# Level 5 of a chunked linear attention in one product per chunk and head, with two edits to the order of copies and of a merge's loops

## Chip, cores and metric

One core of one Trainium2 chip. The metric is the device time of one execution in microseconds (us); lower is better. TensorE multiplies, VectorE and ScalarE work on the results, SyncE starts the transfers. fp32 products are recorded in two parts each, so a group of 24 products stands as x48 in the trace.

## What is computed

```python
def _attn_ref(r, k, v, w, u):          # r, k, v, w: (4, 8, 768, 48)
    for t in range(S):
        cur = np.einsum('bhd,bhe->bhde', u[None] * kt, vt)
        y[:, :, t] = np.einsum('bhd,bhde->bhe', rt, state + cur)
        state = wt[:, :, :, None] * state + np.einsum('bhd,bhe->bhde', kt, vt)

x = attn_out.transpose(0, 2, 1, 3).reshape(3072, 384)
x = _moe_ref(x, phi, w1, w2)           # soft routing: 8 experts, 4 slots each
h = np.maximum(x @ w_in, 0.0)
return (h * h @ w_out)                 # 384 -> 2048 -> 384
```

A decayed outer-product state runs along 768 positions for each of 32 heads; a soft mixture of experts and a squared-ReLU block follow. The change lies in the attention alone.

## The kernel before

The attention treats four heads in a round, 8 rounds in all. The heads of a round are two pairs, s = 0 and 1; in a pair, head h = 0 sits on partitions 0 to 47 and h = 1 on 64 to 111. The 768 positions are 12 chunks of C = 64 (PER = 6 is the number of 128-position blocks, SUB = 32 half a chunk).

Inside a chunk the matrix aa (64 x 64 for each chunk and head) says how much position j gives to position t. It is built in six levels. Level lv treats blocks of 2^lv positions: what the left block of a neighbouring pair gives to the right one. For a level TensorE multiplies the scaled `k` by the scaled `r` of all chunks into the PSUM tile `lbank` (`level`, L482, L493 and L509), VectorE multiplies `rk` by the decay of the level (`update`, L1087), and writes the entries that belong to the level over those in `aa` through a mask (`merge`, a predicated copy, L1109). Levels 1 to 3 use one product for both heads of a chunk; ScalarE first spreads the right blocks of `r` of the two heads over a tile `wide` with zeros beside them (`widen`, L855). Level 0 and level 4 have 24 products with 64 columns of weights, one for each chunk and head. Level 5 joins the two halves of a chunk: rows 0 to 31 of a chunk, columns 32 to 63. It has 12 products (L493), one for a head and a block of two neighbouring chunks, with 96 columns of weights and 64 moving columns, of which only the parts for one and the same chunk are used. VectorE has no merge for it: ScalarE copies the two used parts to `aa` (`top_level_out`, L865), for each pair in two instructions.

The rest of a round: `turn_input` (L433) transposes the inputs of the next round to `tbank`, and ScalarE copies them out (`input_out`, L796, to `wl`, `rt`, `rk`). `turn_k` (L446) transposes the finished `k` of the last round, ScalarE copies it to `k_tok` (`k_out`, L826), `k_times_v` (L463) makes one outer product for each chunk, `kv_out` (L834) copies it, and a scan on VectorE (L1116) runs over the chunks. `y_near` (L526) multiplies `aa` by `v`, `y_far` (L542) `rk` by the scanned state, and `y_to_x` (L872) copies the result. All of that of round rd is done in the first half of round rd + 1, or in its course, between the levels of the new round.

Every engine works through its own list in the order in which the code issues it, and waits on counters of the others. So the order of each list is written by hand: TensorE's in the loop over rounds ("level(rd, 0, 0), turn_k(rd - 1, 0), level(rd, 1, 0), turn_k(rd - 1, 1), level(rd, 0, 1), ..."), ScalarE's in `for rd in range(ROUNDS)` of its block, VectorE's at the end of its block. The waits that matter here:

```python
if lv == 0: ... pe.wait_ge(top_out[s], 2 * rd)         # level 0 of the next round reuses lbank
if use >= 2: pe.wait_ge(t_evac, t_out[use - 2])        # a transpose reuses one of two tbanks
pe.wait_ge(widened[s], ...)                            # levels 1 to 3 need their wide
act.wait_ge(level_mm[s], 6 * (rd + 1))                 # top_level_out needs level 5
dve.wait_ge(level_mm[s], 6 * rd + lv + 1)              # update and merge need their level
```

After the attention come the routing and the experts (some 56 us) and then, from 310 us on, the two products of the last block (L748, L758 to L760).

Of the kernel before, what the change touches and what calls it, by code (L numbers as in the profile page):

```python
# [13 lines left out]
def fused_kernel(nc, r, k, v, w, u, phi, w1, w2, w_in, w_out, out, debug=None):  # L14
    B, H, S, D = r.shape
    P = 128
    C = 64
    SUB = 32
    NC = S // C
    PER = S // P  # L20
    LEVELS = 6
    ROUNDS = B * H // 4
    HB = 64
# [9 lines left out]
    NB = 2 * PER  # L33
# [27 lines left out]
    with ctx:  # L61
# [29 lines left out]
        masks = sb("masks", [P, 5, C], I32)  # L91
# [75 lines left out]
        lbank = [pb(f"lbank{s}", 1024) for s in range(2)]  # L167
# [17 lines left out]
        level_mm = sem2("level_mm")  # L185
# [81 lines left out]
        def level_view(ap, m):  # L267
            return ap.rearrange("p n (b two m) -> p (n b) two m", two=2, m=m)
# [144 lines left out]
        def _(pe):  # L413
# [53 lines left out]
            def level(rd, s, lv):  # L467
                m = 1 << lv
                if lv == 0:
                    pe.wait_ge(t_evac, t_out[t_use[rd, s, 1, 1]])  # L470
                    if rd > 0:
                        pe.wait_ge(top_out[s], 2 * rd)
                else:
                    pe.wait_ge(merged[s], 5 * rd + lv)
                    pe.wait_ge(updated[s], 6 * rd + lv)
                src = rt[s] if lv == 0 else rk[rd % 3][s]
                if lv in WIDE:
                    pe.wait_ge(widened[s], 2 * (len(WIDE) * rd + WIDE.index(lv) + 1))
                    for c in range(NC):
                        i, par = divmod(c, 2)  # L480
                        dst = lbank[s][C * par:C * par + C, 0:2 * PER * SUB].rearrange("p (h x) -> p h x", h=2)
                        last = nc.tensor.matmul(dst[:, :, SUB * i:SUB * i + SUB], src[:, 1, C * c:C * c + C],  # L482
                                                wide[s][:, :, SUB * c:SUB * c + SUB], start=True, stop=True)
                    last.then_inc(level_mm[s], 1)
                    return
                if lv == LEVELS - 1:
                    for i in range(PER):
                        t0 = P * i
                        for h in range(2):
                            a, b = HB * h, HB * h + HB  # L490
                            at = 512 + (PER * h + i - PER) * C
                            mov = src[a:b, 0, t0:t0 + P].rearrange("p (c two m) -> p c two m", two=2, m=m)[:, :, 1, :]
                            last = nc.tensor.matmul(lbank[s][0:C + SUB, at:at + C].rearrange("p (c m) -> p c m", m=m),  # L493
                                                    src[a:b, 1, t0:t0 + C + SUB], mov, start=True, stop=True)
                    last.then_inc(level_mm[s], 1)
                    return
                for c in range(NC):
                    i, par = divmod(c, 2)
                    t0 = C * c
                    for h in range(2):  # L500
                        a, b = HB * h, HB * h + HB
                        width = SUB if lv else C
                        at = 512 + (PER * h + i - PER) * width
                        dst = lbank[s][C * par:C * par + C, at:at + width]
                        mov = src[a:b, 0, t0:t0 + C]
                        if lv:
                            dst = dst.rearrange("p (n m) -> p n m", m=m)
                            mov = mov.rearrange("p (n two m) -> p n two m", two=2, m=m)[:, :, 1, :]
                        last = nc.tensor.matmul(dst, src[a:b, 1, t0:t0 + C], mov, start=True, stop=True)  # L509
                last.then_inc(level_mm[s], 1)  # L510

            def y_near(rd, s):
# [44 lines left out]
            for rd in range(ROUNDS):  # L557
                late = rd > 0
# [66 lines left out]
            for half in range(2):  # L625
                for kb in range(KB):
                    for b in range(B):
                        last = nc.tensor.matmul(bank[4 + half][SL * b:SL * b + SL, 0:384], phi_sb[:, kb, :],
                                                xt_view(2 * (KB * b + kb) + half), start=(kb == 0), stop=(kb == KB - 1))
# [4 lines left out]
            for half in range(2):  # L634
                for i in range(GT):
                    c = GT * half + i
                    last = nc.tensor.transpose(bank[half][:, i * P:(i + 1) * P], lt[:, c * P:(c + 1) * P], ident[:])
# [8 lines left out]
            for half in range(2):  # L646
                src = dd[:, GT * half:GT * half + GT].rearrange("p c b n -> p (c b n)")
                last = nc.tensor.matmul(bank[4 + half][:, 0:384], ones[:], src, start=True, stop=True)
# [144 lines left out]
        def _(act):  # L793
# [51 lines left out]
            def widen(rd, s, lv):  # L845

                m = 1 << lv
                act.wait_ge(updated[s], 6 * rd + lv)
                if lv > WIDE[0]:
                    act.wait_ge(level_mm[s], 6 * rd + lv)  # L850
                elif rd > 0:
                    act.wait_ge(level_mm[s], 6 * (rd - 1) + WIDE[-1] + 1)
                for h, (a, b) in enumerate(HEADS):
                    right = rk[rd % 3][s][a:b, 0, :].rearrange("p (n two m) -> p n two m", two=2, m=m)[:, :, 1, :]
                    nc.scalar.activation(wide[s][a:b, h, :].rearrange("p (n m) -> p n m", m=m), right, ACT.Copy)\  # L855
                        .then_inc(widened[s], 1)

            def top_level_out(rd, s):

                act.wait_ge(level_mm[s], 6 * (rd + 1))  # L860
                for par in range(2):
                    rows = slice(C * par, C * par + SUB)
                    src = lbank[s][rows, 512 - PER * C:512 + PER * C].rearrange("p (n c t) -> p n c t", c=2, t=SUB)
                    src = src[:, :, par, :]
                    nc.scalar.activation(aa[rd % 2][s][rows, :, SUB:C], src, ACT.Copy).then_inc(top_out[s], 1)  # L865

            def y_to_x(rd, s):
# [24 lines left out]
            for rd in range(ROUNDS):  # L892
                ahead = rd < ROUNDS - 1
                late = rd > 0
                if late:
                    k_out(rd - 1, 0)
                if late:
                    k_out(rd - 1, 1)
                def next_out(first, count):
                    if ahead:  # L900
                        inputs_out(rd + 1, first, count)

                if late:
                    kv_out(rd - 1, 0)
                widen(rd, 0, 2)
                if late:
                    kv_out(rd - 1, 1)
                next_out(0, 1)
                widen(rd, 1, 2)
                next_out(1, 2)  # L910
                widen(rd, 0, 3)
                next_out(3, 2)
                widen(rd, 1, 3)
                next_out(5, 1)
                if late:
                    y_to_x(rd - 1, 0)
                next_out(6, 1)
                for s in range(2):
                    spread_w(rd, s)
                next_out(7, 2)  # L920
                next_out(9, 1)
                top_level_out(rd, 0)
                if late:
                    y_to_x(rd - 1, 1)
                next_out(10, 2)
                if ahead:
                    widen(rd + 1, 0, 1)
                top_level_out(rd, 1)
                if ahead:
                    widen(rd + 1, 1, 1)  # L930
            for s in range(2):
                k_out(ROUNDS - 1, s)

# [97 lines left out]
        def _(dve):  # L1031
# [58 lines left out]
            def merge(rd, s, lv):  # L1090

                dve.wait_ge(level_mm[s], 6 * rd + lv + 1)
                if lv:
                    dve.wait_ge(merged[s], 5 * rd + lv)
                elif rd > 1:
                    dve.wait_ge(near_mm[s], rd - 1)
                width = SUB if lv else C
                at = 0 if lv in WIDE else 512 - PER * width
                data = lbank[s][:, at:at + NB * width].rearrange("p (n t) -> p n t", t=width)
                dst = aa[rd % 2][s][:]  # L1100
                mask = masks[:, lv].unsqueeze(1)
                if lv:
                    dst = level_view(dst, 1 << lv)[:, :, 1, :].rearrange("p (n b) m -> p n b m", n=NB)
                    data = data.rearrange("p n (b m) -> p n b m", m=1 << lv)
                    mask = masks[:, lv].rearrange("p (b two m) -> p b two m", two=2, m=1 << lv)[:, :, 1, :].unsqueeze(1)
                    mask = mask.to_broadcast([P, NB, C >> (lv + 1), 1 << lv])
                else:
                    mask = mask.to_broadcast([P, NB, C])
                nc.vector.copy_predicated(dst, mask, data).then_inc(merged[s], 1)  # L1109
# [183 lines left out]
```

## Time and profile before

| what | value |
|---|---|
| median of 3 runs | 537.76 us (533.3 to 538.28) |
| profiled execution | 541.06 us |
| its span, first to last instruction | 539.1 us |
| mean granted clock of TensorE | 0.984 |
| TensorE: products, weight loads | 7516 and 7516; products busy 487.9 us (91%) |
| VectorE | 334.0 us (62%), 583 instructions |
| ScalarE | 333.9 us (62%), 689 instructions |

Times in rows are us from the start of the span. PE is TensorE (PEld its weight loads), DVE is VectorE, ACT is ScalarE. A bracket at the end of a row says how long the engine sat idle before it and who ended that; "issue" means nothing that the profile shows.

### The profile page before, as it was taken

The numbers are of one execution on the slowest core, as the hardware profiler recorded it, in microseconds if no ns is written. First come the engines' busy times: TensorE is split into PE (matmuls) and PEld (weight loads), VectorE is DVE, ScalarE is ACT, GpSimd is POOL, SyncE is SP. The second block draws the span as 40 slices with busy tenths as digits, with TensorE's granted clock in tenths as the row PEclk, the third lists the DMA queues.
The fourth block names the chain that finished last, engine by engine and source line by source line (L and its number), as shares of the span: only waits on it lengthen the run. The fifth ranks groups of instructions, "written<-read, shape, count | busy, mean of one in ns | idle before, by whom it ended". The sixth has DMA issues, their size and how long they took to land.

```text
span 539.1 us, 18119 instructions
## 1 busy us (share of the span) xinstructions
PE 487.9 (91%) x7516; PEld 432.1 (80%) x7516; DVE 334.0 (62%) x583; ACT 333.9 (62%) x689; POOL 13.7 (3%) x21
## 2 busy tenths in 40 slices
PE   5688989798989898788889899999999999999996
PEld 3576878687878786777435489999999999999996
DVE  8687888788888787743441286555555555555552
ACT  5677786778787777453222376666566656665663
POOL 9000000000000000000000000000000000000000
PEclk9888999999999999979999999999999999999999
DMA  8785375757363614764999430101010101010101
GB/s 166 135 171 117 69 180 110 179 114 127 60 125 64 119 26 139 212 208 136 316 399 373 144 117 1 45 1 45 0 46 1 44 0 44 0 44 1 45 0 44
DMA packets 129385, 56.19 MB, mean 104 GB/s; under 512 B 103328, under 2 KB 128928, under 8 KB 128928
## 3 DMA queue, kind: packets, MB, share of 16 engines
q1 hardware_dynamic: 126112, 54.53, 38.6%
q8 instruction: 57, 0.93, 0.7%
q10 hardware_dynamic: 3200, 0.59, 0.6%
q14 instruction: 16, 0.13, 0.1%
HBM read 50.38 MB, written 4.72 MB: 102 GB/s over the span
## 4 chain that ended last, share of the span: by engine, by line
PE 71%; ACT 11%; SPq 6%; issue 5%; DVE 4%; DMA 2%; ACTq 0%; DVEq 0%
PE bank L758 13%; PE bank L760 12%; PE bank L759 12%; PE lbank L482 5%; ACT wide L855 5%; PE ybank L526 4%; PE bank L748 4%; PE ybank L542 4%; PE tbank L433 4%; SPq L282 3%; SPq L374 2%; PE lbank L509 2%; PE lbank L493 2%; DMA w_hi<-in_moe_w_dram 2%; ACT aa L865 1%
## 5 line engine op out<-in xcount | busy, mean ns | idle before, releaser
L758 PE MATMUL bank<-wo_high,h_high 128*128 128x384 f32 x384 | 128.8, 335 | 1.4 <-DVE h_low L1253 1.2
L759 PE MATMUL bank<-wo_low,h_high 128*128 128x384 f32 x384 | 128.4, 334 | 0.0
L760 PE MATMUL bank<-wo_high,h_low 128*128 128x384 f32 x384 | 128.4, 334 | 0.0
L999 ACT ACTIVATE h_relu<-bank 128x384 f32<-128x384 f32 x128 | 63.0, 492 | 72.7 <-PE bank L748 72.4
L1251 DVE CAST h_high<-h_sq 128x384 fp32r<-128x384 f32 x128 | 46.0, 359 | 95.1 <-PE bank L760 86.3
L1087 DVE TENSOR_TENSOR rk<-rk,wl 112x768 f32<-112x768 f32 x80 | 76.5, 956 | 40.6 <-PE lbank L482 22.4
L1253 DVE TENSOR_TENSOR h_low<-h_sq,h_high 128x384 fp32r<-128x384 f32 x128 | 71.5, 559 | 4.4
L758 PEld LDWEIGHTS bank<-wo_high,h_high 128*128 128x128 f32 x384 | 72.1, 188 | 2.6 <-issue 2.2
L759 PEld LDWEIGHTS bank<-wo_low,h_high 128*128 128x128 f32 x384 | 72.1, 188 | 0.0
L760 PEld LDWEIGHTS bank<-wo_high,h_low 128*128 128x128 f32 x384 | 72.1, 188 | 0.0
L1003 ACT ACTIVATE h_sq<-h_relu 128x384 f32<-128x384 f32 x128 | 67.4, 527 | 4.1
L1109 DVE COPY_PREDICATED aa<-masks,lbank 128x384 f32<-128x384 int32 (+1 forms) x80 | 59.8, 748 | 3.2 <-PE lbank L509 3.2
L433 PE MATMUL tbank<-ident,nat 128*112 128x128 f32 x288 | 48.7, 299 | 6.8 <-DMA nat<-in_w_dram 2.3
L855 ACT ACTIVATE wide<-rk 48x384 f32<-48x384 f32 x96 | 51.2, 533 | 5.8 <-DVE rk L1087 3.8
L482 PE MATMUL lbank<-wide,rk 128*64 128x64 f32 x1152 | 46.3, 232 | 8.7 <-ACT wide L855 6.8
L482 PEld LDWEIGHTS lbank<-wide,rk 128*64 128x64 f32 x1152 | 39.8, 143 | 16.9 <-issue 13.2
L433 PEld LDWEIGHTS tbank<-ident,nat 128*112 128x112 f32 x288 | 31.5, 141 | 13.8 <-issue 4.5
L748 PE MATMUL bank<-c_st,m_st 128*128 (+1 forms) x126 | 42.2, 335 | 0.0
L526 PE MATMUL ybank<-v_tok,aa 64*64 64x48 f32 x768 | 25.9, 219 | 0.2 <-issue 0.2
L526 PEld LDWEIGHTS ybank<-v_tok,aa 64*64 64x64 f32 x768 | 24.0, 135 | 1.1 <-issue 0.6
L872 ACT ACTIVATE xs<-ybank 128x288 f32<-128x288 f32 x32 | 11.4, 408 | 20.8 <-PE ybank L542 20.8
L796 ACT ACTIVATE rt<-tbank 112x384 f32<-112x384 f32 x32 | 16.9, 528 | 11.5 <-PE tbank L433 11.4
(127 smaller groups left out, 547.6 us busy)
## 6 DMA issues: line engine op xcount, KB each, us to landing
w_sb<-in_moe_w_dram SPq DMA_DIRECT2D x32, 384.0 KB, 4.1
w_hi<-in_moe_w_dram SPq DMA_DIRECT2D x16, 384.0 KB, 9.2
v_tok<-in_v_dram SPq DMA_DIRECT2D x32, 144.0 KB, 3.1
w_lo<-in_moe_w_dram SPq DMA_DIRECT2D x1, 4608.0 KB, 16.4
out_dram<-o_sb SPq DMA_DIRECT2D x8, 576.0 KB, 3.0
nat<-in_r_dram SPq DMA_DIRECT2D x62, 72.0 KB, 2.5
nat<-in_k_dram SPq DMA_DIRECT2D x62, 72.0 KB, 2.6
nat<-in_w_dram SPq DMA_DIRECT2D x60, 72.0 KB, 2.6
```

The costliest lines, as they stand in the source:

```text
L433: last = nc.tensor.transpose(bank[0:TOK, g * P:(g + 1) * P], nat[s][:, x, at:at + TOK], ident[:])
L482: last = nc.tensor.matmul(dst[:, :, SUB * i:SUB * i + SUB], src[:, 1, C * c:C * c + C], wide[s][:, :, SUB * c:SUB * c + SUB], start=True, ...
L526: last = nc.tensor.matmul(ybank[rows, at:at + D], aa[rd % 2][s][rows, PER * h + i, :], v_tok[s][rd % (1 + s)][rows, i, h, :], start=(i == ...
L748: nc.tensor.matmul(h_bank[fb % 2][:, 0:GT * P], m_st[:, fb * P:(fb + 1) * P], c_st[:, bass.ds(g * (GT * P), GT * P)], start=True, stop=Tru ...
L758: nc.tensor.matmul(acc, hi, wo_high[:, fb, :], start=(fb == 0), stop=False)
L759: nc.tensor.matmul(acc, hi, wo_low[:, fb, :], start=False, stop=False)
L760: last = nc.tensor.matmul(acc, lo, wo_high[:, fb, :], start=False, stop=(fb == NF - 1))
L855: nc.scalar.activation(wide[s][a:b, h, :].rearrange("p (n m) -> p n m", m=m), right, ACT.Copy)\
L999: nc.scalar.activation(h_relu[fb % 2][:], h_bank[fb % 2][:, 0:GT * P], ACT.Relu).then_inc(relu_done, 1)
L1003: nc.scalar.activation(h_sq[fb % 2][:], h_relu[fb % 2][:], ACT.Square).then_inc(sq_done, 1)
L1087: nc.vector.tensor_tensor(scaled_half(rk[rd % 3][s], m), scaled_half(rk[rd % 3][s] if lv else rt[s], m), by, ALU.mult).then_inc(updated[s], 1)
L1253: nc.vector.tensor_tensor(h_low[i][:], h_sq[i][:], h_high[i][:].bitcast(F32), ALU.subtract)\
```

## The change

Three edits. `level` loses its branch for level 5: this level now goes through the loop over all 12 chunks and both heads, with 32 columns of weights and 32 moving columns for each product (24 products in place of 12), and `top_level_out` reads a dense area of `lbank`. In ScalarE's list the top level of pair 1 is copied ahead of `widen` of pair 0 for the next round, and `widen` of pair 1 comes in the next round between the `k_out` of pair 0 and that of pair 1. And the merge of level 1 walks its elements in another order: inside the 12 blocks the two neighbours are the outer loop and the 16 places 4 elements apart the inner one, on all three operands.

```diff
@@ TensorE, level
-                if lv == LEVELS - 1:
-                    for i in range(PER):
-                        t0 = P * i
-                        for h in range(2):
-                            a, b = HB * h, HB * h + HB
-                            at = 512 + (PER * h + i - PER) * C
-                            mov = src[a:b, 0, t0:t0 + P].rearrange("p (c two m) -> p c two m", two=2, m=m)[:, :, 1, :]
-                            last = nc.tensor.matmul(lbank[s][0:C + SUB, at:at + C].rearrange("p (c m) -> p c m", m=m),
-                                                    src[a:b, 1, t0:t0 + C + SUB], mov, start=True, stop=True)
-                    last.then_inc(level_mm[s], 1)
-                    return
                 for c in range(NC):
                     i, par = divmod(c, 2)
                     t0 = C * c
+                    rows = C if lv < 5 else SUB
...
-                        dst = lbank[s][C * par:C * par + C, at:at + width]
+                        dst = lbank[s][C * par:C * par + rows, at:at + width]
...
-                        last = nc.tensor.matmul(dst, src[a:b, 1, t0:t0 + C], mov, start=True, stop=True)
+                        last = nc.tensor.matmul(dst, src[a:b, 1, t0:t0 + rows], mov, start=True, stop=True)
@@ ScalarE, top_level_out
-                    src = lbank[s][rows, 512 - PER * C:512 + PER * C].rearrange("p (n c t) -> p n c t", c=2, t=SUB)
-                    src = src[:, :, par, :]
+                    src = lbank[s][rows, 512 - PER * SUB:512 + PER * SUB].rearrange("p (n t) -> p n t", t=SUB)
@@ ScalarE, order
                 if late:
                     k_out(rd - 1, 0)
-                if late:
+                    widen(rd, 1, 1)
                     k_out(rd - 1, 1)
...
+                top_level_out(rd, 1)
                 if ahead:
                     widen(rd + 1, 0, 1)
-                top_level_out(rd, 1)
-                if ahead:
-                    widen(rd + 1, 1, 1)
@@ VectorE, merge
-                    dst = level_view(dst, 1 << lv)[:, :, 1, :].rearrange("p (n b) m -> p n b m", n=NB)
-                    data = data.rearrange("p n (b m) -> p n b m", m=1 << lv)
...
+                    order = "p n m b" if lv == 1 else "p n b m"
+                    dst = dst.rearrange("p n (b two m) -> p n b two m", two=2, m=1 << lv)[:, :, :, 1, :]
+                    dst = dst.rearrange("p n b m -> " + order)
+                    data = data.rearrange("p n (b m) -> " + order, m=1 << lv)
```

ScalarE's list from the end of round 0 to the start of round 1, before (L796 is `input_out`, L855 `widen`, L865 `top_level_out`, L826 `k_out`, L834 `kv_out`; the number at the end of `rk` and `aa` is the pair):

```order
L796 ACTIVATE rk_1<-tbank 112x384
L855 ACTIVATE wide<-rk_0 48x384 x2
L865 ACTIVATE aa_1<-lbank 32x12x32 x2
L855 ACTIVATE wide<-rk_1 48x384 x2
L826 ACTIVATE k_tok<-tbank 128x336 x4
L834 ACTIVATE kv<-ybank 112x288
```

The same place now (L786 is `input_out`, L845 `widen`, L854 `top_level_out`, L816 `k_out`, L824 `kv_out`):

```order
L786 ACTIVATE rk_1<-tbank 112x384
L854 ACTIVATE aa_1<-lbank 32x12x32 x2
L845 ACTIVATE wide<-rk_0 48x384 x2
L816 ACTIVATE k_tok<-tbank 128x336 x2
L845 ACTIVATE wide<-rk_1 48x384 x2
L816 ACTIVATE k_tok<-tbank 128x336 x2
L824 ACTIVATE kv<-ybank 112x288
```

The copy to `aa_1` is the first of the turn now, and the copy of `rk_1` to `wide` stands between the two copies to `k_tok` of pair 0 and the two of pair 1.

TensorE's list at the end of a round, before:

```order
L493 MATMUL lbank<-rk_0 96x64 x12
L542 MATMUL ybank<-kv,rk_1 64x48 x24
L433 MATMUL tbank<-ident,nat 112x128 x6
L493 MATMUL lbank<-rk_1 96x64 x12
L509 MATMUL lbank<-rt 64x64 x24
```

The same place now (L499 is the loop of `level`, L532 `y_far`):

```order
L499 MATMUL lbank<-rk_0 32x32 x24
L532 MATMUL ybank<-kv,rk_1 64x48 x24
L433 MATMUL tbank<-ident,nat 112x128 x6
L499 MATMUL lbank<-rk_1 32x32 x24
L499 MATMUL lbank<-rt 64x64 x24
```

The places are the same, and only the shape and the number of the level-5 products differ. VectorE's list has the same instructions at the same places; the merge of level 1 has the shape 128x12x2x16 where it had 128x192x2.

## Rows read from the trace of the kernel before

**Rows 1.** Busy time by stretch: PE, PEld, DVE, ACT, POOL, then clock, DMA share, GB/s.
```profile
149.00:176.00 27.00, 24.43 (x712) 21.17 (x711) 22.55 (x32) 21.03 (x46) 0.00 (x0) 1.00 0.51 95
...
230.00:254.00 24.00, 20.57 (x388) 18.47 (x388) 9.85 (x15) 11.85 (x28) 0.00 (x0) 0.88 0.52 155
```

**Rows 2.** The chain that ended last, 144 to 170 us: start, us, what.
```profile
146.18 1.17 PE lbank L493 x24
147.35 1.22 PE ybank L542 x48
...
155.12 0.85 PE lbank L482 x24
155.97 0.69 PE ybank L463 x44
...
168.44 0.83 PE lbank L509 x48
```

**Rows 3.** ScalarE's timeline, 150 to 162 us: start, us, engine, line, operation.
```profile
150.43 1.14 ACT L855 ACTIVATE wide<-rk 48x384 f32<-48x384 f32 x2
151.59 0.99 ACT L865 ACTIVATE aa<-lbank 32x384 f32<-32x384 f32 x2
152.60 1.13 ACT L855 ACTIVATE wide<-rk 48x384 f32<-48x384 f32 x2
...
154.87 0.79 ACT L826 ACTIVATE k_tok<-tbank 128x336 f32<-128x336 f32 x2 [0.31 <-PE tbank L446]
156.69 0.76 ACT L834 ACTIVATE kv<-ybank 112x288 f32<-112x288 f32 x2 [1.03 <-PE ybank L463]
```

**Rows 4.** TensorE's timeline, 152 to 156 us.
```profile
152.72 0.93 PE L509 MATMUL lbank<-rt 64*64 64x64 f32 x48 [0.65 <-ACT aa L865]
154.35 0.77 PE L446 MATMUL tbank<-ident,rk 112*128 112x112 f32 x6 [0.70 <-ACT k_tok L826]
155.05 0.92 PE L482 MATMUL lbank<-wide,rk 128*64 128x64 f32 x24
155.90 0.74 PE L463 MATMUL ybank<-v_tok,k_tok 64*48 64x48 f32 x44
```

**Rows 5.** VectorE's timeline, 150 to 162 us (the merges are of level 0, 1, 2).
```profile
150.54 0.96 DVE L1087 TENSOR_TENSOR rk<-rk,wl 112x768 f32<-112x768 f32 x1 [0.66 <-PE lbank L493]
...
152.28 1.02 DVE L1109 COPY_PREDICATED aa<-masks,lbank 128x768 f32<-128x768 int32 x1
...
156.89 1.02 DVE L1109 COPY_PREDICATED aa<-masks,lbank 128x384 f32<-128x384 int32 x1
...
161.51 0.58 DVE L1109 COPY_PREDICATED aa<-masks,lbank 128x384 f32<-128x384 int32 x1
```

**Rows 6.** TensorE's timeline: the first turn, a stop, and the last level 5.
```profile
42.46 0.93 PE L509 MATMUL lbank<-rt 64*64 64x64 f32 x48 [1.20 <-ACT aa L865]
44.11 1.06 PE L446 MATMUL tbank<-ident,rk 112*128 112x112 f32 x6 [0.72 <-ACT k_tok L826]
45.10 1.55 PE L482 MATMUL lbank<-wide,rk 128*64 128x64 f32 x24
46.58 1.20 PE L463 MATMUL ybank<-v_tok,k_tok 64*48 64x48 f32 x44
...
104.65 0.66 PE L463 MATMUL ybank<-v_tok,k_tok 64*48 64x48 f32 x38 [1.04 <-issue]
...
229.84 2.18 PE L493 MATMUL lbank<-rk 64*96 64x64 f32 x24
```

**Rows 7.** Groups of VectorE's instructions: busy us, mean ns.
```profile
L1182 DVE TENSOR_REDUCE small<-bank 128x32 f32<-128x384 f32 x2 | 1.0, 554 | 0.2 <-PE bank L648 0.2
L1171 DVE TENSOR_REDUCE small<-bank 128x12 f32<-128x384 f32 x2 | 1.0, 548 | 0.0
...
L1040 DVE MEMSET w_scan<- 128x48 f32 x2 | 0.2, 98 | 0.0
```

**Rows 8.** VectorE's timeline in the last turn, level 1.
```profile
213.66 0.99 DVE L1109 COPY_PREDICATED aa<-masks,lbank 128x384 f32<-128x384 int32 x1
```

More of the change, by code:

```diff
@@ L1102, in merge @@
                 if lv:
-                    dst = level_view(dst, 1 << lv)[:, :, 1, :].rearrange("p (n b) m -> p n b m", n=NB)
-                    data = data.rearrange("p n (b m) -> p n b m", m=1 << lv)
-                    mask = masks[:, lv].rearrange("p (b two m) -> p b two m", two=2, m=1 << lv)[:, :, 1, :].unsqueeze(1)
-                    mask = mask.to_broadcast([P, NB, C >> (lv + 1), 1 << lv])
+                    order = "p n m b" if lv == 1 else "p n b m"
+                    dst = dst.rearrange("p n (b two m) -> p n b two m", two=2, m=1 << lv)[:, :, :, 1, :]
+                    dst = dst.rearrange("p n b m -> " + order)
+                    data = data.rearrange("p n (b m) -> " + order, m=1 << lv)
+                    mask = masks[:, lv].rearrange("p (b two m) -> p b two m", two=2, m=1 << lv)[:, :, 1, :]
+                    mask = mask.rearrange("p b m -> " + order.replace(" n", "")).unsqueeze(1)
+                    mask = mask.to_broadcast([P, NB] + ([2, C // 4] if lv == 1 else [C >> (lv + 1), 1 << lv]))
                 else:
```

## The prediction

> **What bounds the kernel now.** I read the busy time by stretch first. In a round TensorE has 24.4 of 27 us, VectorE 22.6 and ScalarE 21.0 [rows 1]: no engine fills a round, so the gaps must be found, and whoever waits for whom sets the 27 us. The change doesn't touch the last block, from 310 us on, nor the 56 us of routing and experts before it. All that can move is the attention part, up to about 254 us, and what it gains arrives whole at the end, since the later transfers are started by signals of the stages before them, not by a clock.
>
> Second, the chain that ended last, over one round. It is on TensorE from about 163 to 148.6 us of the round before, through the level-5 product of pair 0 and the far product [rows 2]. There ScalarE takes over: copies of `rt` and `rk`, then `widen` of pair 0, the top level of pair 1, `widen` of pair 1, `k_tok`. I call this the turn. Third, ScalarE's timeline: from 150.4 to 154.9 it runs without a gap; then it waits 0.31 and 1.03 us for TensorE [rows 3]. Fourth, TensorE's: in the turn it waits 0.65 us for the top-level copy (L865) and 0.70 us for `k_tok` (L826) [rows 4]. So two engines wait for each other in turns, and the order of ScalarE's queue decides how long.
>
> **ScalarE's order.** Nothing is added or removed: two `widen` copies (1.13 us) pass behind the two `k_tok` copies of pair 0, and the top-level copy of pair 1 (0.99 us) passes ahead of `widen` of pair 0. I wrote out the turn with the rows' own durations. The last `rk` copy ends at 150.56, or 150.06 if the far product came 0.5 us earlier (below). Then:
> - top level 150.06 to 151.05. TensorE, which needs it for level 0 of pair 1, is through its transposes at 150.9: its wait of 0.65 us shrinks to about 0.1.
> - `widen` of pair 0 to 152.2, `k_tok` of pair 0 to 153.0. The transposes of pair 1 need the first half, at 152.65, and end at 153.45, where before they ended at 155.12. Level 1 of pair 0 starts there: 1.67 us earlier, 0.5 of it from the earlier start and 1.17 from the order.
> - `widen` of pair 1 to 154.15, its `k_tok` to 154.95. TensorE does level 1 of pair 0 (0.85) and the first k-by-v product (0.69) [rows 2] until 155.0, so ScalarE's copy of `kv`, before at 156.69 behind a wait of 1.03, starts at 155.0. Level 1 of pair 1 needs the moved `widen` at 155.0: it is hidden by 0.8 us. The two waits of ScalarE, 1.34 us [rows 3], are nearly gone, which is the most that the order can give before ScalarE itself is full.
>
> What is late next: ScalarE, then gapless from 148.1 to about 163, so `widen` of level 3, after which TensorE leads again, comes as much earlier and no more. VectorE must keep up: it does level 1 of pair 0 from 154.3 instead of 156.0 and, with shorter merges, its level-2 update of pair 0 ends about 2 us earlier. If the merges stay as long as they are, it would delay the rest by some 0.3 us a turn. I take 1.2 us a turn for the order.
>
> **Level 5.** Per round and pair 12 products with 96 columns of weights, recorded as 24, become 24 products with 32 columns, recorded as 48. The old group takes 1.17 us [rows 2]. No 64x32 weights are in the trace. The nearest rows: 48 records with 64 columns of weights and 32 moving, level 4, 0.83 us on the chain (17.3 ns each); 44 records with 48 columns, the k-by-v product, 0.69 (15.7 ns each) [rows 2]. Sixteen columns fewer give 1.6 ns; another sixteen would give 14.1 ns, times 48 = 0.68. Bounds: 0.83 (nothing for fewer columns) and 0.42 (in proportion to the columns). I take 0.67, a gain of 0.50 us, kept between 0.34 and 0.75. Only pair 0's counts in a turn: it stands ahead of the far product, on the chain. Pair 1's ends before ScalarE is through with `rk`, and VectorE waits 0.66 us for it [rows 5], which then has slack. The new shape is weighed against a rule: TensorE starts records 17 ns apart at level 4 [rows 2]. The Trainium skill, TensorE: Matmul & The Clock Gate, section "Wait — 56ns, not 53.3ns?", says that start-to-start never drops below about 25 ns. By that rule 48 records would take 1.2 us and the gain would be gone; this trace disagrees with it for products on different parts of the array.
>
> **The level-1 merge.** The diff also turns its loops: rows of 2 neighbours become rows of 16 with a step of 4 elements. Now it costs 1.02 us for 384 elements, where level 2, rows of 4, costs 0.58 for as many, and level 0 1.02 for 768 [rows 5]. So short rows cost, and 0.57 is what rows of 16 should take. Reads from PSUM with a step of 32 elements cost nothing (554 against 548 ns), nor do VectorE's writes with a step of 12: 98 ns for 48 [rows 7]. But lines touched fit as well: twice as many 4-element lines, twice the time. By that reading 384 separate lines would cost 0.58 + 288 x 4.6 ns (0.44 us over 96 more lines) = 1.9 us. Both ends stay: 0.57 and 1.9. I take 0.57, because the plain strided write shows no such price. On the chain it is worth little, as VectorE is behind ScalarE in rounds 1 to 6; in the last, where VectorE runs gapless through merges, scan and update at 211 to 216 [rows 8], it gives 2 x 0.44.
>
> The Trainium skill, Advanced Engine Details and Errata, section "SBUF Cachelines", says that one access per 16-byte line pays a penalty. It would speak for the second reading; no row here has this operation with such a step.
>
> **The sum.** Seven turns. The first has longer waits (1.20 us for the top level, and 0.72) [rows 6]; the same working gives about 2.4. Five at 0.5 + 1.2 = 1.7 give 8.5. The last gives 1.7 + 0.3 of the merges, 2.0. In the last round both level-5 groups are on the chain, 1.17 and, at half clock, 2.18 [rows 6]: 0.5 + 0.9 = 1.4. After the first turn TensorE ran at half clock (level 1 took 1.55 and k-by-v 1.20 against 0.92 and 0.74 [rows 4, 6]), right behind its waits; that they shrink may save this 1.4: half of it, 0.7. Against it: 768 more instructions on TensorE's 15,032. It now stops some times with nothing to wait for, 1.04 us at 104.65 [rows 6], ten such stops of 6.7 us in all up to 254 us. I take off 1.0, an estimate. Sum: 2.4 + 8.5 + 2.0 + 1.4 + 0.7 - 1.0 = 14.0 us. The profiled execution took 541.06, so 527; the three runs have a median of 537.76, 3.3 lower, and I put the forecast there: 523.8, say 524.
>
> **Rivals.**
> - *Level 5 is no shorter* (floor of 25 ns, or a change of tile shape that drains the array). Against: level 4, which has as many products. The gain loses 8 x 0.5 + 0.9 = 4.9: 9 us, 529.
> - *The merge pays by line*, 1.9 us. VectorE has then 2 x 0.9 more between level 1 and `widen` of level 3 and eats the turn's gain, 1.7 down to about 0.2. Left: 7 x 0.2 + 1.4, 3 us: 535.
> - *The turn gives nothing*: TensorE's waits are only renamed, since ScalarE has the same work. Against: ScalarE's 1.34 us of waiting. Left 8 x 0.5 + 0.9, 5 us: 533.
> - *Slower: the clock.* TensorE fell to half clock at 230 to 254 (mean 0.88) [rows 1] and at 44. Shorter level-5 products leave it less to do in the same time. If it fell (from 2.4 to 1.2 GHz) in every turn, the products that follow it, 0.77 of transposes, 2 x 0.85 of level 1 and 2 x 0.69 of k-by-v [rows 2, 4], together 3.85 us, would take twice as long, 8 x 3.85 - 14 = 17 us would be lost: 555. It decides from 1.75 us of chain work at half clock per round. Against: rounds 2 to 6 run at 1.00 with all their waits, and the waits become shorter.
>
> **How the numbers follow.** Forecast 0.62 (own range 520 to 529), level 5 no shorter 0.12, merge by line 0.12, turn gives nothing 0.09, clock 0.05. The range of 8 in 10 is 518 to 533: below 524 by 0.75 us level-5 gain, the clock and no stops (about 3) and the spread of the runs before; above up to the third rival. About 1%, 5.4 us, is what a measurement tells from no change. Faster: 0.62 + 0.12 + 0.05 (part of the third) = 0.79; within 1%: 0.16; slower 0.05.
>
> **What would show it.** In the profile after: the level-5 groups take 0.67 us; TensorE's wait for L865's successor falls from 0.65 to 0.1; level 1 of pair 0 begins about 5.5 us after the far product ends, not 6.5; the round is near 25 us; level-1 merges take 0.57. Wrong if ScalarE still waits over 1 us a turn, if a merge of level 1 takes over 1.02 us, or if the round stays at 26.7 us.

## The result and the profile after

The changed kernel takes 547.21 us (median of 4 runs, 545.01 to 548.24) against 538.02 for the kernel before (4 runs): 2.0% slower, ratio 1.020 with a 95% interval from 1.0159 to 1.0241. The prediction was 524 and faster. The profiled execution took 546.41 us with a span of 544.6 (before 541.06 and 539.1). In a second, slower state of the chip an execution takes over 1.5% longer than the fastest of its kernel; the ratios leave those runs out, the medians don't, and the two can differ by up to 3 us.

Busy time by stretch, as [rows 1]:

```profile
149.00:176.00 27.00, 22.66 (x707) 19.50 (x698) 23.52 (x30) 20.42 (x45) 0.00 (x0) 1.00 0.48 90
```

TensorE has 1.8 us less to do in 27 us, VectorE 1.0 more, although its stretch holds two instructions fewer. So two things are to be looked for: what keeps TensorE idle, and what makes VectorE slow. TensorE's timeline over a turn, as [rows 4]:

```profile
148.10 0.62 PE L499 MATMUL lbank<-rk 64*32 64x32 f32 x48
148.65 0.73 PE L532 MATMUL ybank<-kv,rk 64*64 64x48 f32 x24
149.97 0.73 PE L532 MATMUL ybank<-kv,rk 64*64 64x48 f32 x24 [0.59 <-issue]
150.64 0.87 PE L433 MATMUL tbank<-ident,nat 128*112 128x128 f32 x6
151.44 0.62 PE L499 MATMUL lbank<-rk 64*32 64x32 f32 x48
151.99 0.93 PE L499 MATMUL lbank<-rt 64*64 64x64 f32 x48
153.95 0.77 PE L446 MATMUL tbank<-ident,rk 112*128 112x112 f32 x6 [1.04 <-issue]
154.65 0.93 PE L499 MATMUL lbank<-rt 64*64 64x64 f32 x48
...
156.23 0.92 PE L482 MATMUL lbank<-wide,rk 128*64 128x64 f32 x24
...
158.04 0.29 PE L463 MATMUL ybank<-v_tok,k_tok 64*48 64x48 f32 x3 [0.27 <-issue]
...
165.74 0.92 PE L482 MATMUL lbank<-wide,rk 128*64 128x64 f32 x24 [1.40 <-ACT wide L845]
```

The waits for ScalarE in the turn (0.65 and 0.70) are gone. In their place stand stops "<-issue", waits for nothing that the profile shows: twenty of 15.3 us in all up to 260 us, where the kernel before has ten of 6.7 (the one at the very start, 1.5 and 1.6 us, left out of both here and below). The level-5 group takes 0.55 us to the next group's start (1.17 before). And level 1 to level 3 take longer: ahead of level 3 TensorE waits 1.40 us for `widen` (L845). VectorE's timeline says why, as [rows 5]:

```profile
157.20 0.96 DVE L1074 TENSOR_TENSOR rk<-rk,wl 112x768 f32<-112x768 f32 x1 [0.53 <-PE lbank L482]
158.07 1.90 DVE L1099 COPY_PREDICATED aa<-masks,lbank 128x384 f32<-128x384 int32 x1
159.57 1.19 DVE L1074 TENSOR_TENSOR rk<-rk,wl 112x768 f32<-112x768 f32 x1
160.66 1.89 DVE L1099 COPY_PREDICATED aa<-masks,lbank 128x384 f32<-128x384 int32 x1
162.16 1.49 DVE L1106 TENSOR_TENSOR_SCAN kv<-w_scan,kv 112x576 f32<-112x576 f32 x1
```

The same instructions in the kernel before:

```profile
156.89 1.02 DVE L1109 COPY_PREDICATED aa<-masks,lbank 128x384 f32<-128x384 int32 x1
157.70 1.00 DVE L1087 TENSOR_TENSOR rk<-rk,wl 112x768 f32<-112x768 f32 x1
158.61 1.02 DVE L1109 COPY_PREDICATED aa<-masks,lbank 128x384 f32<-128x384 int32 x1
159.42 1.33 DVE L1116 TENSOR_TENSOR_SCAN kv<-w_scan,kv 112x576 f32<-112x576 f32 x1
160.66 0.94 DVE L1087 TENSOR_TENSOR rk<-rk,wl 112x768 f32<-112x768 f32 x1
```

The level-1 merge takes 1.90 us where it took 1.02, and the record of the update behind it 1.19 in place of 1.00. The records overlap, so the loss is counted from start to start: from the first merge to the update behind the scan 5.48 us (158.07 to 163.55) in place of 3.77, 1.71 more a round. VectorE runs without a gap from 157.2 to 168, and ScalarE, which had no gap there before, now waits for it 1.10 us:

```profile
164.53 1.07 ACT L845 ACTIVATE wide<-rk 48x384 f32<-48x384 f32 x2 [1.10 <-DVE rk L1074]
```

The page's account of TensorE's instruction transfers:

```profile
q8 instruction: 61, 1.00, 0.7%
```

61 packets of 16 KB; the kernel before has 57, and the run `dense` below, with 4096 instructions more, 74. That is some 240 instructions to a packet, an estimate.

The stops of the kernel before lie at a regular distance too. Between the starts of two stops in a row TensorE has 125, 376, 1875, 251, 373, 377, 252 and 126 product records (85.2 to 228.6 us), within 1% of 1, 3, 15, 2, 3, 3, 2 and 1 times 125.5. The same holds in the changed kernel and in every run below that has stops between 10 and 240 us. So the stops belong to a fixed block of TensorE's list: 125 records with as many weight loads are 250 instructions, and the block is of 256 where no waits stand between them (see `dense64`).

### The profile page after: what moved, and what is told of

The parts are those of the page before. It is cut to its first block, busy times and chain, and to the rows that moved or that the text cites. A ratio compares the mean times of both kernels' runs of the same rounds, so it can differ in the third digit from the quotient of the medians.

```text
span 544.6 us, 18887 instructions
## 1 busy us (share of the span) xinstructions
PE 484.4 (89%) x7900; PEld 427.1 (78%) x7900; DVE 346.7 (64%) x583; ACT 334.0 (61%) x689; POOL 13.7 (3%) x21
## 4 chain that ended last, share of the span: by engine, by line
PE 71%; DVE 10%; issue 8%; ACT 4%; SPq 2%; DMA 2%; ACTq 1%; DVEq 0%
PE bank L748 12%; PE bank L749 12%; PE bank L750 12%; PE lbank L499 5%; PE ybank L516 5%; PE lbank L482 4%; PE bank L738 4%; PE tbank L433 4%; PE ybank L532 4%; DVE rk L1074 3%; DVE aa L1099 2%; SPq L374 2%; PE tbank L446 2%; DVE kv L1106 2%; PE bank L594 2%
## 5 line engine op out<-in xcount | busy, mean ns | idle before, releaser
L1074 DVE TENSOR_TENSOR rk<-rk,wl 112x768 f32<-112x768 f32 x80 | 78.0, 975 | 26.9 <-PE lbank L482 13.8
L1099 DVE COPY_PREDICATED aa<-masks,lbank 128x384 f32<-128x384 int32 (+1 forms) x80 | 73.5, 920 | 7.0 <-PE lbank L499 7.0
L845 ACT ACTIVATE wide<-rk 48x384 f32<-48x384 f32 x96 | 51.1, 533 | 15.9 <-DVE rk L1074 13.9
L516 PE MATMUL ybank<-v_tok,aa 64*64 64x48 f32 x768 | 27.1, 224 | 0.3 <-issue 0.3
L499 PEld LDWEIGHTS lbank<-rk 64*32 64x32 f32 (+1 forms) x1536 | 21.2, 121 | 7.5 <-issue 5.3
L499 PE MATMUL lbank<-rk 64*32 64x32 f32 (+1 forms) x1536 | 24.7, 208 | 2.1 <-DVE aa L1099 1.6
```

Of the source, the lines that this page charges most:

```text
L499: last = nc.tensor.matmul(dst, src[a:b, 1, t0:t0 + rows], mov, start=True, stop=True)
L1074: nc.vector.tensor_tensor(scaled_half(rk[rd % 3][s], m), scaled_half(rk[rd % 3][s] if lv else rt[s], m), by, ALU.mult).then_inc(updated[s], 1)
```

## Experiments: the three parts

Each part of the change was put alone into the kernel before (the hunks of the diff above), and the first two together. First theory (S): a stop comes where TensorE uses up its instructions faster than they arrive, and the level-5 edit, with 768 more, pays for that. Rival (M): only the merge is to blame.

**Level 5 alone**

> The kernel before with the level-5 edit alone (24 products of 32 columns, dense top level). Theory S (TensorE's instructions arrive in blocks of 256, one in about 4 us at the soonest, and 768 more of them cost up to 3 blocks or 12 us of stops): the stops ascribed to issue grow from 6.7 us in ten to over 10 us, and the time is 0 to 6 us above the kernel before although each level-5 group falls from 1.17 to about 0.55 us. Theory M (only the merge is to blame, the level-5 edit gains as predicted): 4 to 6 us faster than before, with stops as before.

Measured: 544.79 us against 537.31 (17 runs of before), ratio 1.0143 (1.0103 to 1.0183): 7.5 us slower. Stops: sixteen, 15.0 us. Theory M is out. Theory S has the stops right, but the time is above its 0 to 6 us. One turn of it reads as the changed kernel's does, a stop behind the short group and one 256 instructions later:

```profile
146.78 0.62 PE L499 MATMUL lbank<-rk 64*32 64x32 f32 x48
147.33 0.73 PE L532 MATMUL ybank<-kv,rk 64*64 64x48 f32 x24
148.66 0.73 PE L532 MATMUL ybank<-kv,rk 64*64 64x48 f32 x24 [0.59 <-issue]
...
152.63 0.77 PE L446 MATMUL tbank<-ident,rk 112*128 112x112 f32 x6 [1.04 <-issue]
```

**ScalarE's order alone**

> The kernel before with ScalarE's new order alone. The prediction's working for the turn gives 1.2 us in each of seven turns, 8 us faster (530). Theory S: the turn holds 250 instructions of TensorE in about 4 us already, so shorter waits turn into stops in part, and the gain is 2 to 6 us.

Measured: 530.89 us, ratio 0.9865 (0.9821 to 0.991): 6.4 us faster, just above theory S's 2 to 6 and below the 8 of the prediction's working. This is the version that beats both kernels. Its turn on ScalarE:

```profile
148.11 0.99 ACT L865 ACTIVATE aa<-lbank 32x384 f32<-32x384 f32 x2
149.12 1.16 ACT L855 ACTIVATE wide<-rk 48x384 f32<-48x384 f32 x2
150.31 0.79 ACT L826 ACTIVATE k_tok<-tbank 128x336 f32<-128x336 f32 x2
151.12 1.14 ACT L855 ACTIVATE wide<-rk 48x384 f32<-48x384 f32 x2
152.28 0.79 ACT L826 ACTIVATE k_tok<-tbank 128x336 f32<-128x336 f32 x2
153.24 0.76 ACT L834 ACTIVATE kv<-ybank 112x288 f32<-112x288 f32 x2 [0.16 <-PE ybank L463]
```

Of 1.34 us of ScalarE's waiting [rows 3] 0.16 is left, and TensorE's wait for the top level is gone; the one for `k_tok` shrank to 0.40. The turn works as it was written out in the prediction.

**The merge alone**

> The kernel before with the new loops of the level-1 merge alone. Theory M: 16 merges of 1.9 us in place of 1.0, two in each round, which VectorE has no room for between level 1 and level 3: 1.0 to 1.8 us a round, 8 to 13 us slower. Rival (ScalarE and TensorE cover it, the loss after came from stops alone): within 3 us of before.

Measured: 545.24 us, ratio 1.0151 (1.0112 to 1.019): 7.9 us slower, without a rise of the stops (five, 4.9 us). The loss is VectorE's, as theory M has it, just under its 8 to 13. Of the 1.71 us that VectorE has more in a round, some 1.0 reaches the time.

**Level 5 and order, with the old merge**

> The changed kernel with the old loops of the merge: level 5 and ScalarE's order. The prediction without its merge term gives 12 to 13 us faster than before. Theory S: the stops of the changed kernel (14.7 us against 6.7) stay and take most of it, so 2 to 7 us faster. Theory M alone: 12 us or more faster.

Measured: 538.15 us, ratio 1.0027 (0.9983 to 1.0071): no gain, less than any of the three expectations. Stops: sixteen, 16.1 us. The parts add up by the medians: 7.5 - 6.4 = 1.1 for these two (0.8 measured), with 7.9 for the merge 9.0 (9.2 measured).

## Experiments: what the merge pays for

The merges of level 1 got another form in each round:

```diff
+                if lv == 1 and rd > 0:      # round: destination, mask, data stepped?
+                    step = {1: (1, 1, 1), 2: (1, 0, 0), 3: (0, 1, 0), 4: (0, 0, 1), 5: (1, 0, 1),
+                            6: (2, 0, 0), 7: (1, 1, 0)}[rd]
+                    dst, mask, data = dsts[step[0]], ms[step[1]], ds[step[2]]
```

> The kernel before, in which each round's level-1 merge reads and writes other elements, 384 each time: round 0 the old loops; 1 the new ones; 2 only the destination stepped by 4 elements (mask and data dense); 3 only the mask stepped; 4 only the data in lbank; 5 destination and data; 6 destination stepped by 2; 7 destination and mask. What it writes is therefore not what the algorithm wants in rounds 2 to 7. Line theory (the destination in SBUF is paid by its 4-element lines, 4.6 ns each): rounds 1, 2, 5 and 7 1.9 us, 3 and 4 0.57, 6 (192 lines) 1.0. Mask theory: 1, 3 and 7 1.9 us, the others 0.57. Data theory (PSUM): 1, 4 and 5 1.9 us.

Measured: 540.86 us in one run.

The merges of rounds 2, 3, 4 and 6 (VectorE's timeline):

```profile
74.23 1.89 DVE L1136 COPY_PREDICATED aa<-masks,lbank 128x384 f32<-128x384 int32 x1
...
102.38 0.87 DVE L1136 COPY_PREDICATED aa<-masks,lbank 128x384 f32<-128x384 int32 x1
...
130.04 0.59 DVE L1136 COPY_PREDICATED aa<-masks,lbank 128x384 f32<-128x384 int32 x1
...
184.77 1.02 DVE L1136 COPY_PREDICATED aa<-masks,lbank 128x384 f32<-128x384 int32 x1
```

Destination alone: 1.89, and 1.86 to 1.89 wherever it is stepped by 4. Data in PSUM alone: 0.59, free. Destination stepped by 2: 1.02, as with the old rows of two. So the destination is paid by how often it goes on to another line of 4 elements: 96 times within 0.58 us, 192 in 1.02, 384 in 1.89 (192 lines, each touched twice), 4.6 ns for each more. The mask alone costs 0.87, which no theory had: a smaller price of its own, hidden behind the destination's.

## Experiments: what the extra instructions cost

**A tiny product ahead of each product of level 5**

```diff
                         for h in range(2):
...
+                            nc.tensor.matmul(lbank[s][0:SUB, at:at + 1], src[a:b, 1, t0:t0 + SUB],
+                                             src[a:b, 0, t0:t0 + 1], start=True, stop=True)
```

> The kernel before with one more tiny product (32 columns of weights, one moving column, overwritten at once) ahead of each of the 12 products of level 5: 768 more instructions on TensorE, as many as the level-5 edit adds, and no group shortened. Theory S: stops ascribed to issue rise from 6.7 to over 12 us and the time by 6 to 11 us, to 544 to 548. Rival (the instructions cost only their own time, 24 records of about 12 ns in each pair-0 group): 2 us, 540.

Measured: 648.97 us, 113 more than the kernel before, with no stop before 314 us and three of 2.8 us in all. Both theories miss, for a reason that the rows show:

```profile
197.36 0.22 PE L492 MATMUL lbank<-rk 64*32 64x1 f32 x2
197.51 0.38 PE L495 MATMUL lbank<-rk 64*96 64x64 f32 x2
197.82 0.22 PE L492 MATMUL lbank<-rk 64*32 64x1 f32 x2
```

A tiny product and a real one take 0.46 us in turns. The same instructions in two blocks:

```diff
+                    for i in range(PER):
+                        for h in range(2):
+                            nc.tensor.matmul(lbank[s][0:SUB, at:at + 1], ...)   # all 12 first
                     for i in range(PER):
```

> The same 12 tiny products a group as in the run with a tiny one ahead of each product of level 5, but all 12 ahead of the 12: the same 768 instructions, and one more change of array shape a group in place of 24. If the change of shape is what cost 112 us there (24 changes at 0.18 us, 4.3 us a group), this kernel loses nearly all of it: a group costs about 0.3 + 0.2 us more than 1.17, and the time is 545 to 552 with the stops. If the tiny products themselves are slow, it stays above 600.

Measured: 547.04 us, ratio 1.0191 (1.0133 to 1.0249). The tiny group takes 0.47 us (0.04 a product) and the real one its 1.17 (0.10 a product), so the alternation was the cost: (0.455 - 0.04 - 0.10) / 2 = 0.16 us for a change between 32 and 96 columns of weights. The tiny product also writes the column of `lbank` that the next real one overwrites, and no run has the one without the other. But the way back, to a tiny product that writes another column, costs more (0.31 - 0.10 = 0.21 us) than the way there (0.15 - 0.04 = 0.11). Both groups of a round became 0.47 us longer (16 x 0.47 = 7.5 us, all of it if it lies on the chain), which leaves little for stops, and the profile has only four, 4.1 us.

**The same number where TensorE waits anyway**

```diff
+                if late:
+                    for n in range(6):
+                        for a in (0, C):
+                            for q in (0, C):
+                                nc.tensor.matmul(ybank[q:q + C, 480 + 8 * a:481 + 8 * a], ident[a:a + C, 0:C],
+                                                 ones[a:a + C, 0:1], start=True, stop=True)
                 level(rd, 1, 0)
```

> The kernel before with 24 more products of 64 columns of weights and one moving column in each of rounds 1 to 7, written to an unused part of ybank, ahead of level 0 of pair 1, where TensorE waits 0.65 us for the top-level copy anyway: 672 more instructions, nearly as many as the level-5 edit adds, in the array shape of their neighbours and with their own time (24 x 31 ns, about 0.7 us) mostly hidden. Theory S: the stops ascribed to issue rise from 6.7 us to 11 or more and the time by 3 to 9 us. Rival (instructions cost only their own uncovered time): at most 1.5 us.

Measured: 541.1 us, ratio 1.0074 (1.0043 to 1.0105): 4.1 us slower, and stops of 7.5 us, not 11. The time is within theory S's 3 to 9, the stops are not. Its products took 0.93 us where 0.65 was free, so some 2 us are their own, and 2 more stay open. The number of instructions alone does not make stops; theory S in its first form, "768 more of them cost up to 3 blocks", falls. What is left is the rate: in `filler_block` level 5 uses 96 instructions in 1.64 us (17 ns each), in the level-5 edit 96 in 0.55 (5.7 ns each).

**The rate itself**

Two blocks of products were added to the kernel before, one behind the attention and one ahead of the last block:

```diff
+            def dense(b0, b1, count):
+                for n in range(count):
+                    a, q = C * (n % 2), C * (n // 2 % 2)
+                    nc.tensor.matmul((b0, b1)[n % 2][q:q + C, 0:1], ident[a:a + C, 0:C], ones[a:a + C, 0:1],
+                                     start=True, stop=True)
```

> The kernel before with two blocks of 512 tiny products (64 columns of weights, one moving column, unused banks; 2048 instructions each): one right after the attention, where transfers of the experts' weights run, one ahead of the last block, where hardly any run. Theory S (TensorE's instructions arrive in blocks of 256, one in about 4 us at the soonest): each block of 2048 takes about 8 x 4 = 32 us, with stops ascribed to issue every 256 instructions, and the kernel takes some 60 us more. Rival (TensorE is fed as fast as it can start them, 17 ns for a weight load and a product, as at level 4): 18 us each without stops, 36 us more.

Measured: 602.81 us in one run beside 536.84, 66 more; the blocks took 30.3 and 29.0 us. Near theory S, but the granted clock fell to 0.50 within them, and then 128 records take 3.5 to 3.6 us by themselves. The verdict was left to 64 moving columns (`0:C` for `0:1`):

> As the run with two dense blocks, but 384 products each with 64 moving columns (1536 instructions), so that TensorE is as busy as at level 0, where 48 records take 0.83 us at 2.4 GHz. In the run before, the clock fell to half within the blocks, and then a pair of weight load and product took 28 ns by itself, which hid the rate at which instructions come; only the first 256 instructions at full clock showed it, used up in 2.04 us and followed by a stop of 1.70. Theory S: where the clock stays full, every 256 instructions (128 records) take 3.5 to 4 us, 2.2 us of work and a stop of 1.3 to 1.8. Rival: 2.2 us per 256 without stops, 13 us a block.

Measured: 581.02 us beside 541.7, one run each. The second block:

```profile
327.07 2.10 PE L624 MATMUL bank<-ones,ident 64*64 64x64 f32 x128 [0.53 <-ACT m_st L1002]
331.07 2.10 PE L624 MATMUL bank<-ones,ident 64*64 64x64 f32 x128 [1.91 <-issue]
334.53 2.10 PE L624 MATMUL bank<-ones,ident 64*64 64x64 f32 x128 [1.36 <-issue]
337.99 2.10 PE L624 MATMUL bank<-ones,ident 64*64 64x64 f32 x128 [1.36 <-issue]
341.45 2.10 PE L624 MATMUL bank<-ones,ident 64*64 64x64 f32 x128 [1.36 <-issue]
345.18 2.09 PE L624 MATMUL bank<-ones,ident 64*64 64x64 f32 x128 [1.64 <-issue]
```

At a clock of 1.00 every 128 product records with their 128 weight loads take 2.1 us of work and then comes a stop, from start to start 3.46 to 4.00 us. So TensorE's instructions come at 256 in 3.5 to 4 us, 13.5 to 15.6 ns each, here with few transfers running, 28 GB/s at 331 to 348 us (in the block behind the attention the first stop was 4.38 us). Inside the attention, beside its transfers, two stops that are one block apart start 3.38 to 5.24 us apart in the changed kernel, 4.14 in the middle of eleven. Now the turn of the changed kernel can be counted: between the stops that end at 149.97 and 153.95 lie 24 + 6 + 48 + 48 = 126 records and as many loads, 252 instructions in 3.98 us. TensorE works 2.9 us of them.

**Fewer products at the old count**

Two kernels with level-5 edit, new order and old merge leave work out: one the products of head 1 in level 4, the other every second block of level 5.

```diff
-                    for h in range(2):
+                    for h in range(1 if lv == 4 else 2):
```

> Level-5 edit and new order with the old merge, but of level 4 only the 12 products of head 0 in each group, so the second head's are left out: TensorE has as many instructions as before the change. Against 538.15 for the same kernel with all products: the products left out are worth at most 16 x 0.42 = 6.6 us. Theory S: the stops also fall from 16 to about 8 us, so 523 to 526. Rival (stops have nothing to do with the count): 531.5 or above.

Measured: 527.49 us, ratio 0.9821 (0.9773 to 0.987), stops 10.5 us, and the time just above theory S's 523 to 526, well below the rival's 531.5. By the ratios 11 us less than with all products, of which their own time is 6.6 at most.

```diff
                         a, b = HB * h, HB * h + HB
+                        if lv == 5 and i % 2:
+                            continue
```

> Level-5 edit and new order with the old merge, but of level 5 only every second block, so 12 of the 24 products of 32 columns are left out in each group. TensorE has exactly the instruction count of before, in the new array shape. Theory S, refined (a stop comes where 256 instructions are used up in less than about 4 us, whatever they are): the group takes some 0.28 us in place of 1.17 with no more instructions, the stops fall from 16 us towards those of the new order alone (8 to 11), and the time is 524 to 529, against 538.2 with all 24 and 530.9 for the order alone. Rival (the stops come with the 64x32 shape, not with the count): stops stay near 16 us and the time near 534 or above.

Measured: 528.89 us (5 runs, 528.16 to 535.65), ratio 0.9804 (0.9747 to 0.9862). The 192 products left out are worth 16 x 0.28 = 4.4 us by their own time, and the kernel is 12 us below the one with all 24 by the ratios (9.3 by the medians). So the new shape with the old number of instructions costs nothing that the time shows. The profiled execution is the slowest of the five, 535.65, and has 16.4 us of stops: in it time and stops are those of the rival, and the forecast of fewer stops was not seen. One profile is a poor measure of them; the verdict rests on the other four runs, 528.16 to 530.26.

**The edit for one pair**

```diff
-                if lv == LEVELS - 1:
+                if lv == LEVELS - 1 and s == 1:      # pair 0 edited; s == 0: pair 1 edited
```

> ScalarE's new order, the old merge, and the level-5 edit for pair 1 alone, whose group is not on the chain. Theory S: half of the added instructions, in the densest place of TensorE's list, and no gain on the chain: 532 to 537, above the order alone (530.9) and above the edit for pair 0 alone (531.8). Rival (instructions are free): 530 to 531.

Measured: pair 1 edited 536.05, ratio 0.9932 (0.9896 to 0.9968). For pair 0 the expectation was:

> ScalarE's new order, the old merge, and the level-5 edit for pair 0 alone, whose product stands on the chain: half of the added instructions and nearly all of the gain. Theory S: 530 to 535, between the order alone (530.9) and both pairs (538.2), stops near 12 us. Rival without stops: 5 us below the order alone, 526.

Measured: pair 0 edited 531.82, ratio 0.991 (0.9878 to 0.9942), stops 10.8 us. By the ratios (0.9865 for the order alone) pair 1's edit, off the chain, costs 3.6 us, and pair 0's, on the chain, 2.4, within overlapping intervals. The cost for pair 0 isn't clear of the noise; what is clear is that the 5 us below the order alone, 526, are not there. What the edit gains on the chain, something takes back.

## Why the prediction was wrong

- **The turn** ("I take 1.2 us a turn for the order"): right in its mechanism. Alone the order gives 6.4 us, of 7 x 1.2 = 8.4 and more in the first turn; the kernel with the order alone keeps the old merge, for which the prediction takes off 0.3 a turn, and 7 x 0.9 = 6.3. In the changed kernel level 1 of pair 0 begins 5.5 us after the far product ends, as forecast, with a stop of 1.04 in it.
- **Level 5, the group**: right in kind and too careful in size: 0.55 us, not 0.67, within 0.42 to 0.83. The floor of 25 ns between starts, from the Trainium skill (TensorE: Matmul & The Clock Gate, section "Wait — 56ns, not 53.3ns?"), isn't seen: 48 records in 0.55 us are 11.5 ns.
- **Level 5, the price**: the step that failed was "Against it: 768 more instructions ... I take off 1.0, an estimate". The ten stops of 6.7 us were in the rows and were taken for noise that grows with the count. They are a limit on the rate, and their distance of 125 to 126 records could have been counted there. The edit puts 48 more instructions in each of 16 groups and takes 0.62 us of work from each; at 13.5 to 15.6 ns an instruction, 48 more take 0.65 to 0.75 us to arrive, and 0.78 at the 4.14 us a block of the changed kernel. In the dense stretch, where nothing else is waited for, that alone cancels the gain. The term was 4.9 - 1.0 = 3.9 us faster; measured, 7.5 slower. The two profiled executions, at nearly the same clock (0.982 and 0.984), differ by 3.5 us, and that adds up: 8.3 us more of stops, less 8 x 0.62 = 5.0 of shorter groups of pair 0. The other 4 us of the 7.5 go along with the clock (last point).
- **The merge**: the step that failed was "I take 0.57, because the plain strided write shows no such price". The other end, 1.9 us from the two levels' rows, was exact (1.90). A memset is not a predicated copy; the rows of the operation itself should have weighed more. The rule of the Trainium skill on SBUF lines (Advanced Engine Details and Errata, section "SBUF Cachelines") was right for this destination. But a mask stepped in the same way costs far less, 0.87, and two elements to a line already cost (1.02 against 0.58). The rival "The merge pays by line" had the mechanism and put it at about 1.5 us a turn, 10.5 in seven. Measured are 7.9 alone and 9.1 on top of the other two parts. Its 535 missed the 547 because level 5 cost 7.5 us in place of gaining 3.9.
- **The clock**: the rival's way, a fall to half clock in every turn, isn't seen. The prediction had 0.05 on it. But part of it came:

```profile
38.00:41.60 3.60, 1.85 (x71) 1.51 (x64) 3.35 (x4) 3.43 (x8) 0.00 (x0) 1.00 0.87 209
41.80:44.80 3.00, 3.00 (x41) 2.61 (x42) 1.02 (x1) 0.94 (x3) 0.00 (x0) 0.50 0.85 202
...
72.40:75.40 3.00, 3.00 (x71) 2.53 (x69) 1.61 (x3) 0.90 (x2) 0.00 (x0) 0.50 0.66 126
```

In the changed kernel two stops of 1.9 us end at 41.8 and 71.3, and behind each the granted clock is 0.50, 1.2 GHz. The mean clock of its four runs is 0.972 to 0.985, and with level 5 alone 0.972 to 0.982. The kernel before, beside that, has 0.982 to 0.999. Over all comparisons it took 533.8 to 537.2 us in the 13 runs with a clock of 0.995 or more, and 539.8 to 542.7 in the five with 0.977 to 0.983. Beside runs of about its own clock the level-5 edit is 1.4 to 4.8 us slower, not 7.5. So about half of its price comes together with a lower clock. That the stops bring the clock down is likely from the order of events, but not shown.

Together: -6.4 for the order in place of about -10, +7.5 for level 5 in place of -3.9, +7.9 for the merge in place of -0.3.

## What to carry over

Before splitting products into more and smaller ones, count TensorE's instructions (each fp32 product is two, with two weight loads) over the densest few microseconds: where they are used up in less than 13.5 to 15.6 ns each (16 in the changed kernel's attention), the stretch is bound by their arrival, and shortening the products gives nothing. Before calling stops noise, count the instructions between them. Read the granted clock of every run, not only of the profiled one. Price a new access pattern by rows of the same operation, above all its destination, before those of any other. And when a change has several parts, expect them apart: the order of two copies alone was a gain of 1.3%.

## What the runs showed that was not expected

- TensorE's instructions arrived at 256 in 3.46 to 4.00 us. The Trainium skill, Runtime: NRT & Kernel Launch, section "Instruction fetch mechanics", has blocks of 256 too and calls the cost of crossing one "mostly hidden"; in the dense run 1.36 to 1.91 us of each block were not.
- A change between products of 32 and of 96 columns of weights costs about 0.16 us. The Trainium skill, TensorEngine Tiling (Array Packing), section "Key Properties", says that changing the tiling mode drains TensorE; the alternating run agrees in kind: 384 changes, 61 us by that price, of its 113. The mean clock fell to 0.871 there, and how much of the rest that is was not separated.
- A predicated copy of 384 elements pays 4.6 ns each time that its destination goes on to another 4-element line, beyond the 96 times of rows of four (0.58, 1.02 and 1.89 us for 96, 192 and 384). The record of what follows on VectorE is 0.16 to 0.19 us longer, but starts within the merge's. Its PSUM source is free at a step of two (0.59).
